# Setting the sums of the first block of the last products ahead, spreading the six weight pairs, and loading the distances by themselves

### What is the reference?

```python
x = transpose(attn(q, k, v, bias(w1, b1, w2)))            # 2304 x 512
h = max(max(x @ w1, x @ w2), x @ w3) @ w_out              # 768 wide inside
out = (1 / (1 + exp(-(h @ w_gate))) * (h @ w_val)) @ moe2_w_out   # 1536 wide inside
```

### Which lines change?

Three things are moved. The table of logarithms is loaded in two pieces: the distances first, ahead of the hidden layer's table, the rest behind it, and the queue starts the loads for attention when the distances have landed. The six weight pairs are prepared in weights 1, 2, 4, 6, 8 and 9 instead of 2 to 7, and the load of the last weight's first block comes in step 11 instead of 9. In the last products, for block 1 alone, `u2_of` and `v_of` (VectorE) and `p1_of` (ScalarE) stand ahead of the sums, casts and low parts of block 2.

```diff
...
@@ -188,8 +188,10 @@
             sp.wait_ge(self.mirrored, t - self.ONE + 1)
 
     def sync_start(self, sp):
+        S = self.S
+        sp.dma_start(self.dist, self.logs[:, 0:S]).then_inc(self.log_loaded, 16)
         sp.dma_start(self.hid[:], self.hidden).then_inc(self.hid_loaded, 16)
-        sp.dma_start(self.log[:], self.logs).then_inc(self.log_loaded, 16)
+        sp.dma_start(self.log[:, S:], self.logs[:, S:]).then_inc(self.rows_loaded, 16)
 
     def store(self, sp, t):
 
@@ -214,6 +216,7 @@
         dve.wait_ge(self.hid_loaded, 16)
         dve.wait_ge(self.log_loaded, 16)
         nc.vector.tensor_scalar(self.u[:], self.dist, self.hid[:, 1:2], None, ALU.mult).then_inc(self.u_done, 1)
+        dve.wait_ge(self.rows_loaded, 16)
         nc.vector.tensor_scalar(self.off[:], self.rowl, self.hid[:, 0:1], None, ALU.mult).then_inc(self.off_done, 1)
         nc.vector.tensor_scalar(self.noff[:], self.rowl, self.hid[:, 0:1], -1.0, ALU.mult, ALU.mult).then_inc(self.noff_done, 1)
         dve.wait_ge(self.u_done, 1)
@@ -453,6 +456,7 @@
 
     def sync(sp):
         made.sync_start(sp)
+        sp.wait_ge(made.log_loaded, 16)
         given.load_qk(sp, 0)
         given.load_ident(sp)
         given.load_qk(sp, 1)
@@ -1408,8 +1412,8 @@
     dn_loaded = weights_loaded[0:KF]
     last2 = Last(nc, carried, down2_w, weights_loaded, [16] * KF + [0] * (8 - KF), t_dram, g_dram, out)
     N2, PAIRS, RES = last2.N, last2.PAIRS, last2.SETS
-    TSTEPS = range(2, 2 + PAIRS)
-    assert TSTEPS.stop < up2.N - 2
+    TSTEPS = (1, 2, 4, 6, 8, 9)
+    assert len(TSTEPS) == PAIRS and TSTEPS[-1] < up2.N - 2
     bank = [space.ps(f"bank{i}", [P, 512]) for i in range(8)]
 
     dn_hi_done, dn_lo_done = sem("dn_hi_done"), sem("dn_lo_done")
@@ -1480,14 +1484,13 @@
             if i + 2 < up2.N:
                 up2.raw_free(sp, i + 2)
                 up2.load_raw(sp, i + 2)
-            if i == 2:
-
-                sp.wait_ge(acts.lo_done[3], 12)
             if i - 1 in TSTEPS:
-                last2.store_pair(sp, i - 1 - TSTEPS.start)
+                last2.store_pair(sp, TSTEPS.index(i - 1))
             if i in TSTEPS:
-                last2.load_pair(sp, i - TSTEPS.start)
-            if i == TSTEPS.stop + 1:
+                if i == TSTEPS[0]:
+                    sp.wait_ge(acts.lo_done[3], 12)
+                last2.load_pair(sp, TSTEPS.index(i))
+            if i == TSTEPS[-1] + 2:
                 sp.wait_ge(last2.t_stored, 32 * PAIRS)
                 last2.load_b(sp, 0)
             if i == up2.N - 1:
...
@@ -1787,11 +1790,16 @@
         for group in last2.OTHERS:
             a_low(1, group)
         for k in range(1, RES):
+            if k == 1:
+                u2_of(k)
+                v_of(k)
             a_sums(k + 1, 0, 4)
             a_low(k + 1, (0, 1))
-            u2_of(k)
+            if k > 1:
+                u2_of(k)
             a_low(k + 1, (2,))
-            v_of(k)
+            if k > 1:
+                v_of(k)
             a_low(k + 1, (3, 4))
             c22_of(k)
             a_low(k + 1, (5, 6))
...
@@ -1955,8 +1963,11 @@
         take_result(2)
         take_result(3)
         for k in range(1, RES):
+            if k == 1:
+                p1_of(k)
             a_high(k + 1, (0, 1))
-            p1_of(k)
+            if k > 1:
+                p1_of(k)
             a_high(k + 1, (2,))
             a_high(k + 1, (3, 4))
             a_high(k + 1, (5, 6))
```

More of the change, by code:

```diff
@@ L104, in __init__ @@
         self.one = None
-        self.log_loaded = sem("log_loaded")
+        self.log_loaded, self.rows_loaded = sem("log_loaded"), sem("rows_loaded")
         self.hid_loaded = sem("hid_loaded")
@@ L1549, in gpsimd @@
             if i - 1 in TSTEPS:
-                last2.pair_sums(pool, i - 1 - TSTEPS.start)
+                last2.pair_sums(pool, TSTEPS.index(i - 1))
     def vector(dve):
@@ L1778, in vector @@
             if i in TSTEPS and c == 3:
-                last2.pair_low(dve, i - TSTEPS.start)
+                last2.pair_low(dve, TSTEPS.index(i))
             if i == up2.N - 1 and c in (1, 2):
@@ L1932, in scalar @@
             if i in TSTEPS and c == 3:
-                last2.pair_high(act, i - TSTEPS.start)
+                last2.pair_high(act, TSTEPS.index(i))
             if i == up2.N - 1 and c:
```

### What did one profiled run look like?

The page is one execution under the profiler, slowest core; times in us unless marked ns, Lnnn a source line. Parts: engine busy times, 40 slices in busy tenths (PEclk is TensorE's granted clock), DMA queues, the critical chain, the costliest instruction groups (busy, mean ns, idle before and its releaser), DMA issues.

```text
span 992.4 us, 23432 instructions
## 1 busy us (share of the span) xinstructions
PE 954.9 (96%) x9390; PEld 888.7 (90%) x9390; DVE 719.2 (72%) x1516; ACT 458.3 (46%) x1029; POOL 259.0 (26%) x391
## 2 busy tenths in 40 slices
PE   5999999999989999999999999999999999989998
PEld 2557878778779999999999999999999999979998
DVE  7996777877779876867847567686867667777872
ACT  6888788877774211112245551424233233343340
POOL 0255656555576411110010041322322110000000
PEclk9999999999999999999999999999999999999999
DMA  5884746452221031121352212344435116965441
GB/s 149 293 278 129 243 126 186 136 153 92 86 80 42 22 126 34 48 71 64 108 153 73 73 54 83 106 154 138 179 131 173 65 48 212 342 189 170 134 123 43
DMA packets 105868, 126.79 MB, mean 128 GB/s; under 512 B 8224, under 2 KB 72864, under 8 KB 105760
## 3 DMA queue, kind: packets, MB, share of 16 engines
q1 hardware_dynamic: 105760, 125.29, 39.8%
HBM read 77.41 MB, written 47.86 MB: 126 GB/s over the span
## 4 chain that ended last, share of the span: by engine, by line
PE 82%; DVE 10%; issue 2%; DMA 2%; POOL 1%; SPq 1%; ACT 1%; DVEq 0%; POOLq 0%
PE bank L1986 44%; PE bank L2016 11%; PE at_score L707 8%; PE bank L2006 8%; PE at_out L731 6%; DVE at_prob L540 4%; PE pb_acc L286 2%; PE at_turn_lower L668 2%; DVE pb_unit L235 2%; DMA scratch_g<-u_r 1%; PE at_score L286 1%; DMA a_sums<-scratch_g 1%; DVE u_r L1599 1%; DVE t_sum_lo L1225 1%; PE at_score L700 0%
## 5 line engine op out<-in xcount | busy, mean ns | idle before, releaser
L1986 PE MATMUL bank<-t_hi,u_hi 128*128 128x288 f32 x1176 | 347.1, 295 | 5.0 <-DVE u_v L1576 4.0
L1986 PE MATMUL bank<-t_hi,u_lo 128*128 128x288 f32 x1176 | 346.9, 295 | 0.0
L1986 PE MATMUL bank<-t_lo,u_hi 128*128 128x288 f32 x1176 | 346.6, 295 | 0.0
L1986 PEld LDWEIGHTS bank<-t_hi,u_hi 128*128 128x128 f32 x1176 | 220.9, 188 | 8.1 <-DVE u_v L1576 6.0
L1986 PEld LDWEIGHTS bank<-t_lo,u_hi 128*128 128x128 f32 x1176 | 221.0, 188 | 0.0
L1986 PEld LDWEIGHTS bank<-t_hi,u_lo 128*128 128x128 f32 x1176 | 221.0, 188 | 0.0
L1808 ACT COPY u_p<-bank 128x288 f32<-128x288 f32 x84 | 33.1, 394 | 228.4 <-PE bank L1986 228.4
L540 DVE CUSTOM_DVE_ANT_0 at_prob<-at_score,ai_bias 128x576 f32<-128x576 f32 x128 | 91.7, 753 | 41.6 <-PE at_score L707 41.5
L507 POOL TENSOR_SCALAR at_prob<-at_prob,at_rinv 128x576 f32<-128x576 f32 x128 | 93.9, 746 | 75.1 <-DVE at_rinv L548 75.1
L2016 PE MATMUL bank<-b_hi,a_hi 128*128 128x256 f32 x336 | 95.3, 284 | 4.8 <-DVE last_v L1645 3.0
L595 ACT ACTIVATE at_prob<-at_prob,at_low 128x576 f32<-128x576 f32 x128 | 98.4, 773 | 0.0
(11 more groups left out here) (139 smaller groups left out, 1817.5 us busy)
## 6 DMA issues: line engine op xcount, KB each, us to landing
scratch_g<-u_r SPq DMA_DIRECT2D x24, 576.0 KB, 3.1
scratch_bias<-bias_out SPq DMA_DIRECT2D x36, 295.5 KB, 4.7
ai_qkv<-in_qkv SPq DMA_DIRECT2D x16, 608.0 KB, 5.9
scratch_h<-u_r SPq DMA_DIRECT2D x12, 576.0 KB, 2.9
h_raw<-scratch_h SPq DMA_DIRECT2D x8, 864.0 KB, 4.7
ai_qkv<-in_qkv SPq DMA_DIRECT2D x16, 320.0 KB, 5.8
ai_bias<-scratch_bias SPq DMA_DIRECT2D x16, 288.0 KB, 2.8
u_raw<-in_moe_w SPq DMA_DIRECT2D x36, 128.0 KB, 3.0
```

Of the source, the lines that this page charges most:

```text
L1986: last = nc.tensor.matmul(to, w[:, weight, kt], t[c][:, act, kt], start=(k < 4 and kt == 0 and s == 0), stop=(kt == 1 and s == 2), skip_gr ...
```

### How long did it take before?

| what | before |
| --- | --- |
| median of the runs | 994.55 us |
| the profiled execution | 994.23 us, span 992.4 us |
| busy over the span | PE 954.9 us (96%), DVE 719.2 us (72%), ACT 458.3 us (46%), POOL 259.0 us (26%) |
| PE busy in 600 to 840 us (gate and value products) | 237.63 us of 240.00 |
| PE busy in 871.90 to 879.10 us | 2.44 us of 7.20, granted clock 1.00 |
| PE busy in 879.10 to 885.20 us | 6.10 us of 6.10, granted clock 0.72 |
| PE busy in 885.20 to 990.00 us | 104.28 us of 104.80, granted clock 1.00 |
| `pair_low` (L1225), its three pieces on the chain of waits in 590 to 866 us | at 665.77, 711.52 and 757.36 us, 1.68 us each |

### What happened to the run time?

About level: a run takes 0.17% less time than it did.

| | before | after |
| --- | --- | --- |
| median of 22 runs each | 994.61 us | 992.88 us |
| the profiled execution | 994.23 us, span 992.4 us | span 990.8 us |
| DVE busy | 719.2 us | 717.3 us |

The ratio is 0.9983, with a 95% interval of 0.9976 to 0.9989: about 1.7 us less, faster beyond the noise and less than 0.2%. The predicted time was 991.6 us, with a range of 989.9 to 993.2. One of the 22 runs of before took 2983.52 us and is not among the fast runs that the ratio compares.

What follows compares the result with a forecast made beforehand. TensorE, busy 96% of the span, was taken to bound the kernel, so only its gaps could be won. 0.8 (pairs) + 1.2 (last products) + 0.9 (start) = 2.9 us off 994.55 gave 991.6 us, range 989.9 to 993.2.

Steps and rivals of the forecast that it cites:

- the pairs: Gate and value products: with two odd weights in the new list, one of TensorE's three waits for VectorE goes, 0.8 us.
- the last products: Block 1: copy and sums set ahead let products 4 and 5 run from 871.9; 0.8 to 2.3 us, likeliest 1.2.
- the start: Kernel start: distances landing first let VectorE begin at 3.8 us and the offsets come about 0.9 us earlier.
- the price of the clock: Last products, block 1: a gap of over 4 us remains and TensorE's clock may fall behind it, costing up to 1.4 us.
- the chain runs on from there through engines: After the start: the 0.9 us lead of the offsets should reach the kernel's end.
- The way to a slower end: Attention's held-back loads come late for the first scores and weight 1 stalls for its pair; about 997 us.

### Why was the prediction right, and where it was not?

The direction was right: 2.9 us less were forecast, 1.7 us less were measured, and 992.88 us lies inside the range of 989.9 to 993.2. The size was too large: faster by over 0.2% was given 0.74, and the measured gain is 0.17% (0.11 to 0.24). Of the three terms of the sum, 0.8 us for the pairs, 1.2 for the last products and 0.9 for the start, the first was half of its real size, the second, which was the largest, was not there, and the third was too large.

**The main cause of the measured gain is the move of the weight pairs away from odd weights.** The prediction said that in the gate and value products three waits of TensorE for the sum v, each behind a pair's low part (a VectorE subtraction of 128x1024) at the end of an odd weight, become two. That was the mechanism. With the pairs moved alone the kernel took 993.42 us beside 994.47 for before, and with five of six pairs in odd weights it took 996.74 us beside 994.58, with five waits in the trace. Among executions with the same mean granted clock, 0.998, the pairs alone took 992.58 us (mean of 6) and before 994.21 (mean of 24), 1.6 us more. Rows of VectorE after the change show why an odd weight is the bad place. At the end of weight 1 the low part starts at 620.50 us, 2.0 us after the last sum of the products (618.50), because two multiplications stand between (1.70 us for the two here, where 0.82 is usual); the sum u, which v waits for, follows at 622.18:

```profile
618.50 0.45 DVE L1624 TENSOR_TENSOR u_tmp<-u_u,bank 128x288 f32<-128x288 f32 x1 [0.34 <-PE bank L1997]
618.88 1.70 DVE L1602 TENSOR_TENSOR u_r<-u_tmp,u_r 128x288 f32<-128x288 f32 x2
620.50 1.75 DVE L1229 TENSOR_TENSOR t_sum_lo<-t_raw,t_sum_hi 128x1024 fp32r<-128x1024 f32 x1
622.18 0.44 DVE L1570 TENSOR_TENSOR u_u<-u_p,bank 128x288 f32<-128x288 f32 x1
...
641.79 0.46 DVE L1624 TENSOR_TENSOR u_r<-u_u,bank 128x288 f32<-128x288 f32 x1 [0.34 <-PE bank L1997]
642.16 1.56 DVE L1229 TENSOR_TENSOR t_sum_lo<-t_raw,t_sum_hi 128x1024 fp32r<-128x1024 f32 x1
643.64 0.44 DVE L1570 TENSOR_TENSOR u_u<-u_p,bank 128x288 f32<-128x288 f32 x1
```

At the end of weight 2, an even one, the low part starts 0.37 us after the last sum (641.79), and TensorE does not wait.

**The size of that term was wrong: 0.8 us predicted, 1.5 measured.** The step took the idle time that the profile names (2.3 us for three waits) for what a wait costs. The matmuls around such a wait start 1.07 us apart instead of 0.12, and the next comes 0.24 us later, so one costs (1.07 - 0.12) + (0.24 - 0.12) = 1.07 us. Beside it three gaps of 0.26, 0.23 and 0.34 us went that no wait names, in the middle of weights 3, 5 and 7, and a gap of the same kind, 0.25 us, came in weight 9. Summed over the gaps of TensorE in the gate and value products, 4.53 us became 3.03. Each of these small gaps stands behind two multiplications and a subtraction of VectorE that together took 2.6 to 2.7 us instead of 1.5 while GpSimd added for a weight pair; whether GpSimd is the cause was not tried by itself.

**The largest term failed: the last products were to bring 0.8 to 2.3 us, likeliest 1.2, and brought nothing that the times show.** The part sets the copy of product 0 and the sums u and v of block 1 ahead of the operands of block 2. With that part alone the kernel took 995.02 us beside 994.47; the change without it took 992.53 us, 2.05 us under before. The prediction had the order of VectorE right, and that product 6 of block 1 would wait for c22, a sum of VectorE that still stands behind the operands of block 2. It took c22 to end at 880.4 on the clock of before, where products 5 and 6 had ended at 884.9. On that clock product 6 was to end 2.3 us earlier, less "up to 1.4 us" for a slower TensorE clock, which leaves 0.9 us (the prediction wrote 0.8).

Two terms were mis-sized. c22 ended at 878.95, and with the 1.9 us by which TensorE was ahead at the stage's first product that is 880.85, 0.45 us later than predicted: it hangs on the landing of block 2's operands, which came 25.8 us after the stage's first product before and 26.2 after. In the eight traces this distance is 25.6 to 26.8 us whatever the order on VectorE, so this half microsecond can be chance; from the landing to the end of c22 it was 8.4 us, as predicted. **The step that failed is the price of the clock.** In the two profiled executions matmuls 0.21 us apart instead of 0.12 were 15 before and 22 after, so the slow stretch cost about 2 us where the prediction allowed 1.4, and 2.3 - 0.45 - 2.0 leaves nothing. The same shows over many executions: a mean granted clock of 0.998 stands beside 24 of 33 executions of before and 9 of 12 of the change without this part, but beside 3 of 11 with this part alone and 1 of 22 of the whole change, whose others read 0.996 or 0.997. With this part alone the 3 took 993.17 us in the mean, the other 8 995.30.

Idle time was 4.76 us before and 4.72 after: moved, not removed. That c22 held TensorE is shown by setting it ahead as well: in the profiled execution the gap and the slow clock of block 1 went, and TensorE's loss in 870 to 900 us fell from 7.61 to 4.73 us, below the 5.7 to 7.7 of the five traces with the old order in this stage. The rest came back as waits in block 2, 3.0 us for v and 0.9 us for the copy. In the medians that kernel took 994.09 us against 995.02, and the intervals overlap.

**The start was right in kind and too large, as its size was read from a late execution.** Predicted: VectorE's first operation at 3.8 us, the offsets 0.9 us earlier, all of it reaching the end. In the profiled executions the operation started at 3.83 instead of 4.72 and the offsets 0.88 us earlier, but only 0.4 us were there at the first scores. With the start alone it took 994.25 us beside 994.47, too small a difference for its noise. The term of 0.9 us failed in two ways. The trace of before had the latest beginning of the five with the old load: VectorE begins at 4.56 us in their mean and at 3.96 in that of the three with the new one, a lead of 0.6 us. And "the chain runs on from there through engines" is not the whole of it: the first matmuls take nearly twice as long as later ones, and the moment at which they get faster differs between executions. The lead at the first scores was 0.5 us in the mean of these traces, and 0.4 without one outlying execution. Attention's loads, held back until 3.64 us (1.65 before), cost nothing that the trace shows. The way to a slower end did not come: weight 1 has its pair's wait, but no stall beyond it.

In sum: 0.4 (start) + 1.5 (pairs) - 0.3 (last stage) = 1.6 us in the profiled executions, and 1.7 us in the medians; the 0.3 is within what that stage differs by itself. The prediction came out in its range by luck in part, because one term too small and two too large partly cancelled.

### What carries over to other kernels?

Where an engine in program order serves TensorE, put side work where that engine has the least of its own to do: the same low part (VectorE's subtraction for a weight pair) costs 1.07 us at the end of an odd weight, where VectorE also multiplies results, and nothing at the end of an even one. When a wait is removed, follow the chain to the next operation that TensorE needs (here c22, the sum that the last block product waits for): if it still stands behind the late work, the gap only moves. Price a short wait by the distance of the matmuls' starts, not by the idle time named. Before a term is read from one trace, look how much the same code differs between traces: at the start and in the last stage here it was as much as the terms themselves.

### What did the runs show of the hardware that was not expected?

The first matmuls of the kernel are slow, and the moment when they get fast does not simply follow their start. Those with 512 columns took 1061 ns at first. In before the four that started at 9.1 to 9.2 us took 984 to 994 ns and those at 10.0 took 593 ns; after the change the four at 9.1 took 1047 to 1057 ns, though TensorE had been at work 0.88 us longer:

```profile
L289 PE MATMUL pb_acc<-pb_unit,pb_hid x4: 1047/1052/1057, 9.1 to 9.1; 128*32 128x512 f32 x4
```

But with the start's part alone the four at 9.1 took 831 to 841 ns, with the same code and the same start of the first. So the moment varies between executions by itself. The chain of waits of the kernel with the pairs alone (start us, us, what):

```profile
6.79 4.94 PE pb_acc L286 x72
```

and that of the kernel with the last products' sums and c22 set ahead, which has the same code here, and whose first 72 matmuls took 1.4 us longer:

```profile
6.84 6.37 PE pb_acc L286 x72
```

This is nearly as large as what the change measures, so a single profiled execution can't price a part at the start. The granted clock of the profile reads 1.00 there in all windows of before and after from 2 to 20 us, while the matmuls of 512 columns take 1061 ns at first and 592 to 617 ns later. In the last stage two waits of 0.9 and 3.0 us in block 2 (in the kernel with c22 ahead) were followed by no stretch of slow matmuls, those of 1.81 and 2.95 us in block 1 of before by 15 of them, and the one of 4.72 us by 22.

Two multiplications of 128x288 on VectorE took 1.95 us in before while GpSimd was adding, and 0.82 us in the same place with the pairs alone, where it was not (middle of weight 3).
